# Causal mixing and two gated layers: block 0 mixed with tokens on partitions, first-block weight splits in fourths, softmax of later blocks in eight parts

**Profile.** The page is one execution under the profiler, slowest core; times in us unless marked ns, Lnnn a source line. Parts: engine busy times, 40 slices in busy tenths (PEclk is TensorE's granted clock), DMA queues, the critical chain, the costliest instruction groups (busy, mean ns, idle before and its releaser), DMA issues.

```text
span 1341.9 us, 20224 instructions
## 1 busy us (share of the span) xinstructions
PE 1221.3 (91%) x5120; PEld 968.3 (72%) x5120; DVE 1215.4 (91%) x1883; ACT 1192.0 (89%) x2195; POOL 1072.0 (80%) x779
## 2 busy tenths in 40 slices
PE   0254689999999999999999999999999999999998
PEld 0132468788888888888878888888888888888876
DVE  3778899999999999999989999999999999999932
ACT  1365799999999999999989999999999999999954
POOL 0295888979798998989788998989797988965554
PEclk9876899999999999999999999999999999999999
DMA  7861422232231222322221322322221312000000
GB/s 151 179 140 44 99 59 52 48 76 48 53 70 31 71 47 52 71 53 48 70 56 28 67 52 52 68 55 48 65 58 35 75 39 52 12 17 1 13 12 12
DMA packets 60395, 76.51 MB, mean 57 GB/s; under 512 B 13168, under 2 KB 39920, under 8 KB 59888
## 3 DMA queue, kind: packets, MB, share of 16 engines
q1 hardware_dynamic: 60272, 75.16, 25.5%
HBM read 58.61 MB, written 8.13 MB: 50 GB/s over the span
## 4 chain that ended last, share of the span: by engine, by line
PE 84%; DVE 5%; issue 3%; ACT 2%; POOL 2%; DMA 2%; SPq 1%; POOLq 0%; ACTq 0%; DVEq 0%
PE acc_a L552 9%; PE h L544 9%; PE acc_a L554 8%; PE acc_b L556 8%; PE acc_b L555 8%; PE acc_a L553 8%; PE h L548 8%; PE h L545 8%; PE h L547 8%; PE h L546 8%; DMA mix_w<-mix_weights 1%; DVE q_recip L884 1%; SPq L292 1%; DVE early L869 1%; DVE early L863 1%
## 5 line engine op out<-in xcount | busy, mean ns | idle before, releaser
L472 POOL TENSOR_TENSOR g_lo<-early,g_hi 128x512 fp32r<-128x512 f32 x256 | 334.2, 1306 | 140.0 <-ACT g_hi L714 139.9
L481 POOL TENSOR_TENSOR g_lo<-late,g_hi 128x512 fp32r<-128x512 f32 x256 | 333.9, 1304 | 24.8 <-ACT g_hi L733 24.8
L544 PE MATMUL h<-x_hi,w_in_hi 128*128 128x512 f32 x512 | 207.6, 406 | 79.0 <-DMA x_tail_lo<-tail_lo 51.5
L552 PE MATMUL acc_a<-g_hi,w_out 128*128 128x512 f32 x512 | 206.0, 402 | 37.3 <-POOL g_lo L472 33.3
L908 DVE SCALAR_TENSOR_TENSOR late<-late,h 128x512 f32<-128x512 f32 x256 | 175.2, 684 | 58.0 <-ACT late L724 56.1
L545 PE MATMUL h<-x_lo,w_in_hi 128*128 128x512 f32 x512 | 204.7, 400 | 0.0
L546 PE MATMUL h<-x_hi,w_in_lo 128*128 128x512 f32 x512 | 204.2, 399 | 0.0
L547 PE MATMUL h<-x_tail_hi,w_in_tail 128*128 128x512 f32 x512 | 204.2, 399 | 0.0
L548 PE MATMUL h<-x_tail_lo,w_in_tail 128*128 128x512 f32 x512 | 204.1, 399 | 0.0
L554 PE MATMUL acc_a<-g_lo,w_out 128*128 128x512 f32 x512 | 203.9, 398 | 0.0
L555 PE MATMUL acc_b<-g_hi,w_out 128*128 128x512 f32 x512 | 203.9, 398 | 0.0
(11 more groups left out here) (68 smaller groups left out, 2438.8 us busy)
## 6 DMA issues: line engine op xcount, KB each, us to landing
mix_w<-mix_weights SPq DMA_DIRECT2D x80, 192.0 KB
mix_w<-mix_weights SPq DMA_DIRECT2D x80, 144.0 KB
x_win<-in_x SPq DMA_DIRECT2D x16, 393.0 KB, 3.6
mix_w<-mix_weights SPq DMA_DIRECT2D x64, 96.0 KB
mix_w<-mix_weights SPq DMA_DIRECT2D x64, 72.0 KB
x_tail_hi<-tail_hi SPq DMA_DIRECT2D x64, 64.0 KB, 2.0
x_tail_lo<-tail_lo SPq DMA_DIRECT2D x64, 64.0 KB, 2.0
out_y<-late SPq DMA_DIRECT2D x16, 256.0 KB, 2.0
```

The source lines that it names most:

```text
L472: nc.gpsimd.tensor_tensor(g1_lo[p][:, :], neg_g[p], g1_hi[p][:, :].bitcast(F32), ALU.subtract).then_inc(g1_lo_ready, 1)
L481: nc.gpsimd.tensor_tensor(g2_lo[p][:, :], gate[p], g2_hi[p][:, :].bitcast(F32), ALU.subtract).then_inc(g2_lo_ready, 1)
L544: pe.matmul(out[:, :], w_hi[:, cols], hi[:, :], start=True, stop=False)
L552: pe.matmul(acc[0][:, :], w[:, c, 0:P], hi[:, :], start=first, stop=False)
```

**Old kernel.**

| | before |
|---|---|
| time, median of 3 runs | 1346.49 us (1346.09 to 1347.18) |
| profiled execution | 1343.76 us, span 1341.9 us |
| TensorE busy | 1221.3 us, 91% |
| VectorE busy | 1215.4 us, 91% |
| ScalarE busy | 1192.0 us, 89% |
| GpSimd busy | 1072.0 us, 80% |
| DMA, first four of 40 slices | 151, 179, 140, 44 GB/s |
| TensorE busy, first eight slices, tenths | 0 2 5 4 6 8 9 9 |

**Computes.**

```python
def _attn_ref(x, weight_gen):             # x 2 x 4096 x 192, weight_gen 2 x 4096 x 8 x 7
    w = weight_gen - np.max(weight_gen, axis=-1, keepdims=True)
    w = np.exp(w)
    w = w / (np.sum(w, axis=-1, keepdims=True) + 1e-09)
    x_pad = np.concatenate([np.zeros((B, K - 1, D)), x], axis=1)
    ...
    out = np.einsum('bshk,bskhg->bshg', w, x_unf)

def _moe_ref(x, w_in, w_out, a, b):       # w_in 192 x 2048, w_out 2048 x 192
    h = x @ w_in
    P = a[0] + a[1] * h + a[2] * h**2 + a[3] * h**3
    Q = 1.0 + np.abs(b[0]) * np.abs(h) + np.abs(b[1]) * h**2
    return (P / (Q + 1e-06)) @ w_out

def _moe2_ref(x, w_in, w_out):
    h = x @ w_in
    return (h * np.clip(h + 3.0, 0.0, 6.0) / 6.0) @ w_out
```

**Modification.** Block 0 is mixed with four neighbouring tokens to a partition: the softmax weights are used where they lie, VectorE mixes three of the four tokens of a partition (with sources and products partly in PSUM) and GpSimd the fourth, eight TensorE transposes turn the result, and ScalarE and VectorE split it straight out of PSUM into the operands, with no copy of the tail by DMA. The first segment, -2, is gone. The weights are split in fourths (the w_in rests on GpSimd but for the tail of w_in2, two fourths of w_in1 before the first product), and TensorE waits for one fourth at a time. The softmax of the later blocks is done in eight parts: part 0 is block 1, every later part two blocks; parts 0 and 1 come at the start, parts 2 to 7 in segments 0, 2, ..., 10. VectorE, ScalarE and GpSimd are unrolled and no longer loop. The last y tail is summed in place on the upper partitions. The host lays out the inputs accordingly and puts the tokens of block 0 back in order.

```diff
-FIRST_TOKENS = 2 * BLOCK
-PARTS = 4
+PARTS = 8
-FIRST, LAST = -2, NB
+FIRST, LAST = -1, NB
+def part_blocks(part):
+    return (1, 2) if part == 0 else (2 * part, 2 * part + 2)
...
-        ROUND_STEPS = {3: ((0, 0), (0, 1)), 7: ((1, 0), (1, 1)), 10: ((2, 0),), 11: ((2, 1),), 14: ((3, 0), (3, 1))}
-        LO_STEPS = {4: ((0, 0), (0, 1)), 5: ((0, 2), (0, 3)), 11: ((2, 0),),
-                    12: ((2, 1), (2, 2)), 15: ((3, 0), (3, 1), (3, 2))}
-        TAIL_STEPS = {8: (0, 1, 2, 3)}
+        IN1_HI = {0: (2, 3)}
+        IN1_LO = {0: (2,), 1: (3,)}
+        OUT1_HI = {1: (0, 1), 4: (2, 3)}
+        OUT1_LO = {2: (0, 1), 6: (2,), 7: (3,)}
+        IN2_TAIL_HI = {5: (0, 1, 2, 3)}
+        IN2_TAIL_LO = {7: (0, 1, 2, 3)}
+        IN2_HI = {8: (0, 1), 9: (2, 3)}
+        IN2_LO = {9: (0,), 11: (1,), 13: (2,), 15: (3,)}
+        OUT2_HI = {11: (0, 1), 18: (2, 3)}
+        OUT2_LO = {13: (0,), 15: (1,), 19: (2,), 20: (3,)}
+        def part_steps(s, at):
+            part = (s + 4) // 2
+            return {at: part} if s >= 0 and s % 2 == 0 and part < PARTS else {}
+        MAX_AT, SUB_AT, EXP_AT, SUM_AT, SCALE_AT = 7, 10, 10, 11, 14
...
 # sync queue, start
+            sp.dma_start(w_rows, gen_head[:, :]).then_inc(w_rows_loaded, 16)
+            load_gen(0)
+            sp.dma_start(x_rows, x_head[:, :, :]).then_inc(x_rows_loaded, 16)
...
+            sp.dma_start(slot0, w_in1[0:P, :]).then_inc(in1_staged, 16)
+            load_tail(w_in1, in1_tail_staged)
+            sp.wait_ge(gen_scaled, 1)
+            store_gen(0)
+            sp.dma_start(w_slot(slot2), w_half(w_out1, 0)).then_inc(out1_staged[0], 16)
...
 # sync queue, segment -1
+                    sp.wait_ge(out_lo[0], 8)
+                    sp.dma_start(slot0, w_in2[0:P, :]).then_inc(in2_staged, 16)
...
 # VectorE, block 0
-            for k in range(K):
-                mix_first_tap(k)
+            def row_product(k):
+                src = x_bank[:, k:k + ROWS, 0:D] if k + ROWS <= 8 else x_rows[:, k:k + ROWS, :]
+                wk = w_rows.rearrange("p (t h k) -> p t h k", h=H, k=K)[:, 0:ROWS, :, k:k + 1] \
+                    .to_broadcast([P, ROWS, H, G])
+                dve.tensor_tensor(by_head(rows_sum if k == 0 else row_part(k)), by_head(src), wk,
+                                  ALU.mult).then_inc(rows_mixed, 1)
...
+            dve.wait_ge(x1_first_hi, 1)
+            dve.tensor_tensor(x1[0][1][:, :], h2, x1[0][0][:, :].bitcast(F32), ALU.subtract).then_inc(x1_first_lo, 1)
...
 # TensorE
+            for part, out in enumerate((h2, h1[2])):
+                for t in range(TPP):
+                    last = pe.transpose(out[:, t * P:(t + 1) * P], mixed[:, t, part * P:(part + 1) * P], ident)
+                last.then_inc(x1_turned, 1)
...
+                        if s == -1 and c % 4 == 0:
+                            pe.wait_ge(in_lo[0], c // 4 + 1)
+                            pe.wait_ge(in1_tail_lo, c // 4 + 1)
```

More of the change, by code:

```diff
@@ L1 @@
 from contextlib import ExitStack
+from itertools import accumulate
 import concourse.bass as bass
@@ L24, with part_tokens, build_program @@
 SUB = P // H
+LINE = 16
 WIN = HALF + HALO
-FIRST_TOKENS = 2 * BLOCK
-FIRST_N = FIRST_TOKENS // SUB
-PARTS = 4
-PART_TOKENS = (TOKENS - FIRST_TOKENS) // PARTS
-PART_N = PART_TOKENS // SUB
+TPP = BLOCK // P
+PARTS = 8
 SHIFT = 6
+A_TAPS = 4
 LOOP_FROM, LOOP_BLOCKS, LOOPS = 1, 6, 2
-FIRST, LAST = -2, NB
-def build_program(nc, x, gen_first, gen_rest, w_in1, w_out1, a, b, w_in2, w_out2, y):
+FIRST, LAST = -1, NB
+def part_blocks(part):
+    return (1, 2) if part == 0 else (2 * part, 2 * part + 2)
+def part_tokens(part):
+    first, end = part_blocks(part)
+    return (end - first) * BLOCK // SUB
+def build_program(nc, x, x_head, gen_head, gen, w_in1, w_out1, a, b, w_in2, w_out2, y):
     F = w_in1.shape[1]
@@ L107, in rest_stat @@
-        def rest_stat(part):
-            start = rest_stats + (part % 2) * PART_N
-            return late[:, start:start + PART_N]
+        head = mix_w[:, :, :].rearrange("p k n -> p (k n)")
+        HEAD_W = TPP * H * K
+        HEAD_X = (HALO + TPP) * D
+        PART0 = K * BLOCK // SUB
+        sizes = [HEAD_X, HEAD_W, TPP * 2 * P, 2 * D, P, TPP * H, PART0, BLOCK // SUB, 2 * PART0, 2 * BLOCK // SUB]
+        ends = list(accumulate(sizes))
+        assert ends[-1] <= K * MIX
+        x_rows, w_rows, mixed, mix_rows, ident, stat_rows, part0_w, part0_stat, part1_w, part1_stat = [
+            head[:, end - size:end] for size, end in zip(sizes, ends)]
@@ new lines, in build_program, with gen_w, gen_stat @@
+        x_rows = x_rows.rearrange("p (t d) -> p t d", d=D)
+        mixed = mixed.rearrange("p (t d) -> p t d", d=2 * P)
+        assert ends[5] >= A_TAPS * MIX
+        part_buf = late[:, 3 * BLOCK:4 * BLOCK]
+        def gen_w(part):
+            n = part_tokens(part)
+            buf = (part0_w, part1_w)[part] if part < 2 else part_buf[:, 0:K * n]
+            return buf.rearrange("p (k n) -> p k n", k=K)
+        def gen_stat(part):
+            n = part_tokens(part)
+            return (part0_stat, part1_stat)[part] if part < 2 else part_buf[:, K * n:(K + 1) * n]
@@ new lines, in build_program, with tail_slot, tail_half, fourth @@
+        slot0 = late[:, 0:F]
+        slot1 = late[:, F:F + NW * D]
+        slot2 = mix[:, :, :].rearrange("p a n -> p (a n)")
+        def tail_slot(i):
+            half = i // 2
+            return slot1[half * D2:(half + 1) * D2, fourth(F, i % 2)]
+        def tail_half(m, i):
+            half = i // 2
+            return w_in_tail[m][half * D2:(half + 1) * D2, fourth(F, i)]
+        def fourth(n, i):
+            return slice(i * (n // 4), (i + 1) * (n // 4))
+        coef = sb("coef", [P, 7])
@@ L127, in build_program @@
-        rest_loaded = [sem(f"rest_loaded{part}") for part in range(PARTS)]
-        first_stored = sem("first_stored")
-        rest_stored = [sem(f"rest_stored{part}") for part in range(PARTS)]
+        w_rows_loaded = sem("w_rows_loaded")
+        x_rows_loaded = sem("x_rows_loaded")
+        gen_loaded = [sem(f"gen_loaded{part}") for part in range(PARTS)]
+        gen_stored = [sem(f"gen_stored{part}") for part in range(PARTS)]
         x_loaded = sem("x_loaded")
@@ L190, in build_program, with all_segments @@
         x2_tail_lo_ready = sem("x2_tail_lo_ready")
-        lo_split_pool = sem("lo_split_pool")
         def count(turn, per, block, more):
             return turn * (LOOP_BLOCKS * per) + (block * per + more)
+        def all_segments(segment):
+            for s in range(FIRST, LAST + 1):
+                segment(0, s)
         def segments(eng, segment):
@@ L282, in build_program, with gen_cols @@
         MIX_DMAS = len(MIX_ROWS)
+        GEN_ENDS = list(accumulate(K * part_tokens(part) for part in range(PARTS)))
+        def gen_cols(part):
+            return slice(GEN_ENDS[part] - K * part_tokens(part), GEN_ENDS[part])
+        ROW_STEPS = 2 * K
         @block.sync
@@ L293, in load_mix_w, with load_gen, store_gen @@
                                  src.partition_broadcast(rows)).then_inc(loaded, 16)
[L295 to L318, removed]
+            def load_gen(part):
+                sp.dma_start(gen_w(part), gen[:, gen_cols(part)].rearrange("p (k n) -> p k n", k=K)
+                             ).then_inc(gen_loaded[part], 16)
+            def store_gen(part):
+                n = part_tokens(part)
+                start = part_blocks(part)[0] * BLOCK
+                for hd in range(H):
+                    dst = mix_weights[hd, :, start:start + SUB * n].rearrange("k (s n) -> s k n", s=SUB)
+                    sp.dma_start(dst, gen_w(part)[hd * SUB:(hd + 1) * SUB, :, :]).then_inc(gen_stored[part], 16)
             def w_half(w, half):
@@ L324, in w_slot, with load_tail @@
                 return slot[:, 0:NW * D].rearrange("p (c d) -> p c d", c=NW)
[L326 to L331, removed]
+            def load_tail(w, staged):
+                for half in (0, 1):
+                    sp.dma_start(slot1[half * D2:(half + 1) * D2, 0:F // 2],
+                                 w[P:D, half * F // 2:(half + 1) * F // 2]).then_inc(staged, 16)
@@ new lines, in _ @@
+            store_gen(0)
+            sp.dma_start(w_slot(slot2), w_half(w_out1, 0)).then_inc(out1_staged[0], 16)
+            load_x(0, 1)
+            load_gen(1)
+            sp.wait_ge(x1_turned, 2)
+            sp.wait_ge(gen_stored[0], 16 * H)
+            load_mix_w(0, 1, slice(0, A_TAPS), mix_w_a)
+            sp.wait_ge(in1_tail_lo, 4)
+            load_tail(w_in2, in2_tail_staged)
+            sp.wait_ge(in_lo[0], 4)
+            sp.dma_start(w_slot(slot0), w_half(w_out1, 1)).then_inc(out1_staged[1], 16)
@@ L333, in mix_done @@
+            sp.wait_ge(gen_scaled, 2)
+            store_gen(1)
+            sp.wait_ge(gen_stored[1], 16 * H)
+            load_mix_w(0, 1, slice(A_TAPS, K), mix_w_b)
             def mix_done(turn, blk, taps):
[L335 to L338, removed]
```

(199 more changed lines are left out.)

362 lines of the change are left out of this document (146 added, 216 removed).

**Effect.** Run time went down by 2.6%.

| | before | after |
|---|---|---|
| time, median | 1346.84 us (4 runs, 1346.09 to 1349.19) | 1311.55 us (4 runs, 1308.81 to 1315.33) |
| ratio | | 0.974, 95% interval 0.9719 to 0.9761 |
| profiled execution | 1343.76 us, span 1341.9 us | 1315.33 us, span 1313.5 us |
| TensorE, VectorE busy | 1221.3, 1215.4 us | 1222.8, 1208.1 us |
| ScalarE, GpSimd busy | 1192.0, 1072.0 us | 1196.3, 1093.7 us |

The kernel became 35.3 us faster by the medians. The profiled execution of the changed kernel is the slowest of its four, so the two traces differ by less, 28.4 us of span.

What follows compares the result with a forecast made beforehand. Once both layers run, TensorE and VectorE were taken to bind together at 4.65 us a chunk step. Sum: 1346.5 - 24 (earlier first product) - 24 (fewer stalls) + 5 (later softmax parts) = 1303.5 us; predicted 1303, range 1287 to 1323 us.

Steps and rivals of the forecast that it cites:

- An earlier first product: Start of the kernel, block 0 without round trip or tail copies: first product near 27 us instead of 51.5, 24 us gained.
- VectorE's operations on 576 elements: Mixing of block 0: fourteen VectorE operations at about 0.75 us each, 10.5 us in all.
- Fewer stalls in the first chunks: From the first product to 200 us: 37 us of stalls by weight splits and softmax chains, another 24 us gained.
- 13 of them were to stay: First chunks: about 13 us of stalls stay, above all ScalarE awaiting w_in2 at chunk 8 and GpSimd nearly full in block 0.
- The later softmax parts: Six later parts in the full middle: about 2.7 us of VectorE work each, some hidden, 5 us lost in all.

**Why the prediction was right on the whole, and where it was wrong.**

The forecast was 1303 us with 1287 to 1323 us as its range; 1311.55 us was measured.

**Main cause.** The first product starts at 25.4 us instead of 51.5 us, because block 0 no longer reloads its softmax weights from memory, spread over the 24 partitions of a head, and no longer copies its tail by DMA. By the two traces VectorE begins to mix 19.1 us earlier (at 10.68 instead of 29.80 us), mixes for 11.2 instead of 14.6 us, and the first product follows 3.5 instead of 7.1 us behind. With only the mixing of block 0 and its reload cut out of the kernel before, the first product came 21.9 us earlier and the time fell by 22.3 us, to 1324.03 us. By this rate the 26 us of the change count whole, and they are most of the 35.3 us.

**An earlier first product, forecast as 24 us from a start near 27 us: right.** The pieces were nearly as sized: of VectorE's operations on 576 elements all but one took about 0.75 us, the size that the forecast took from an operation on 768.

**Fewer stalls in the first chunks, forecast as another 24 us: too large by half.** Counted by matmuls, the kernel before did 111 us of chunk steps in the 148.5 us from its first product to 200 us, so 37 us were stalls, and 13 of them were to stay. By the same count the changed kernel did 149.6 us of steps (447 matmuls) in 174.6 us, so 25 us stayed and the term was worth 12 us. The part that came true is the softmax: without the arithmetic of its four parts the kernel before ran in 1330.05 us, 16.3 us faster, and TensorE's wait for GpSimd's g_lo fell from 33.3 to 18.5 us. In the changed kernel this wait is 0.3 us. The gains of the softmax and of the start add: both cuts together gave 0.9688 of the time before, the product of the two is 0.9704.

**Why 25 us stayed: named wrongly.** ScalarE was said to wait at chunk 8 for w_in2 to land, and GpSimd to be nearly full. From 60 to 110 us ScalarE waited for no transfer, and neither TensorE (but for the 0.3 us) nor VectorE waited for GpSimd. What holds the first chunks is the rounding itself, in ScalarE's own queue between the activations that VectorE waits for. After the first product ScalarE spends 7.4 us on w_in tails, 3.5 us on w_in and 4.6 + 1.6 us on w_out, 17.1 us, where it was 2.0 + 2.0 + 3.2 = 7.2 us before; VectorE stands idle for 24.9 us up to 200 us, 19.6 us of it for this wait, which was 8.6 us before. The instructions of ScalarE around the worst place:

```profile
58.65 0.63 ACT L826 ACTIVATE early<-early 128x512 f32<-128x512 f32 x1 [0.39 <-DVE early L1019]
59.18 5.10 ACT L783 CAST w_in_tail<-late 64x512 fp32r<-64x512 f32 x8
64.31 0.60 ACT L814 ACTIVATE early<-h 128x512 f32<-128x512 f32 x1
```

Eight tail roundings in a row take 5.1 us, and VectorE, which finished at 61.1 us, starts again at 66.28 us. With 3.7 us of such roundings moved ahead of the first product, into time in which ScalarE only waited, VectorE's wait at 31 us fell from 5.33 to 1.48 us and the kernel took 1308.52 us, 3.0 us less. That is the only one of these waits that a run took away; for the others the cause is read from the trace.

Three things make up the growth from 7.2 to 17.1 us. All of w_out1 is rounded behind the first product, about 3 us that lay ahead of it before. So are two fourths of w_in1, 3.7 us. And w_in2, its tails and the rest of it, takes 7.4 us instead of 4.0, mostly because the changed kernel rounds each fourth of a tail twice, once into the lower and once into the upper 64 partitions, where the kernel before rounded it once: the eight roundings above are four fourths. The cutting up adds the least. A rounding of 512 columns takes 616 ns, of 1024 columns 1037 ns and of 2048 columns 1899 ns, so each has about 0.19 us that doesn't shrink, and one on 64 partitions costs as much as one on 128 (616 and 608 ns for 512 columns). The Trainium skill, page "VectorE: DVE Perf Modes", section "The TRN2 errata — SBUF-src ops pay a fixed extra latency per instruction", gives ScalarE 224 cycles plus one for each element from SBUF at 1.2 GHz; by it 512, 1024 and 2048 columns would take 613, 1040 and 1893 ns, and the trace agrees within 1%.

**The later softmax parts, forecast as 5 us given back: right in kind, too small.** Without the arithmetic of parts 2 to 7 the changed kernel took 1298.69 us, ratio 0.9647, so they cost 12.5 us, about 2.1 us each. The forecast let VectorE's 3% of slack hide most of about 2.7 us of work a part; in the trace a part has 3.4 us. The slack hides about 40% of that: a part takes about 8 matmuls out of its stretch, 1.9 us, as VectorE is at 98 to 99% there and TensorE waits for it. So moving the softmax gained at most 16.3 us in the start and cost 12.5 us later.

**Not foreseen: the jump of TensorE's loop.** VectorE, ScalarE and GpSimd were unrolled, TensorE not. At its one jump back it stood 3.51 us, ran at 0.54 of the full clock from 640 to 645 us, and the stretch from 600 us held 394 matmuls; unrolled, it held 423 and the kernel took 1307.52 us, 4.0 us less. This is not all a cost of the change: before, with all four engines jumping, the same stretch held 414. Without the late softmax parts the changed kernel held 414 there again, so unrolling the other three engines gained nothing at this place, and the part that falls there makes the dip deeper. It is not the only thing that does: with the softmax arithmetic taken out of the kernel before the stretch held 404, with block 0 unmixed as well 402. What sets the depth stays open.

**The sum.** By the two traces: 26.1 us from the earlier first product and 12.5 us from fewer stalls up to 200 us, less 10.2 us given back behind 200 us (the first late part falls before it), are the 28.4 us between the spans. The medians differ by 35.3 us, as the profiled execution of the changed kernel was 3.8 us above its median and that of the kernel before 3.1 us below its own. By the cut kernels: start 26, softmax out of the first chunks at most 16, late parts -12.5 give 30 us of the 35.3. The other 5 us aren't settled: each difference between two kernels is uncertain by some 3 us, and the weight splits in fourths, which were never undone alone, hide in them. The terms for the stalls and for the late parts missed by 12 and 7.5 us, both toward slower, and the start by 2 us the other way: 17 us in all, while the median lies only 8.5 us above the forecast. That it came so near is in part luck.

**What to carry to other kernels.**

Where a later stage is saturated, each microsecond taken off the time to its first unit of work is one off the end, so look there first for round trips through memory. Moving work from the start into a saturated middle pays only the difference: do not count on the idle share of the second busiest engine to hide it. Here 3.4 us of VectorE work cost about 2 us of time, though VectorE had 3% of slack. An engine that has no wait in the trace can still be what the others wait for; count what was put into its queue between the operations that feed the bottleneck, and count it twice where an operation is done once for each half of the partitions.

**What the runs showed of the hardware that was not expected.**

**VectorE took longer in three places where GpSimd was running, twice with both sources in SBUF.** The same VectorE subtraction of 512 elements took 2.70 us in the kernel before, under a GpSimd operation from 48.05 to 50.38 us, and 0.69 us with block 0 unmixed, where it began just after GpSimd's had ended. In the changed kernel the last product of the mixing, which alone reads x from SBUF and not from PSUM, took 1.31 us instead of 0.76, and a copy of 192 elements, with one source, 1.18 us, where with GpSimd idle a copy of 768 elements took 0.95 us in the kernel with block 0 unmixed. Both fall among GpSimd's splits, and so do the two additions between them, which read one source from PSUM and kept their length (1.53 us for both):

```profile
17.90 1.31 DVE L982 TENSOR_TENSOR h<-mix_w 128x576 f32<-128x576 f32 x1
19.13 1.53 DVE L998 TENSOR_TENSOR mix_w<-h,mix_w 128x576 f32<-128x576 f32 x2
20.70 1.18 DVE L1000 COPY mix_w<-mix_w 128x192 f32<-128x192 f32 x1
```

```profile
17.33 1.26 POOL L521 TENSOR_TENSOR w_in_tail<-late,w_in_tail 64x512 fp32r<-64x512 f32 x1
18.67 1.66 POOL L516 TENSOR_TENSOR w_in_lo<-late,w_in_hi 128x512 fp32r<-128x512 f32 x1
20.48 1.26 POOL L521 TENSOR_TENSOR w_in_tail<-late,w_in_tail 64x512 fp32r<-64x512 f32 x1
```

The Trainium skill, page "GPSIMD Engine Reference", section "Specifications", states that GpSimd shares its SBUF interfaces with VectorE, with contention where VectorE has two SBUF inputs; the first two of these cases agree. So the sources in PSUM are likely a part of why the mixing was as short as it was; no run put them back into SBUF.

**The longer pause was paid twice.** Before the 3.51 us pause, at the jump of its loop, TensorE's matmuls were 0.23 us apart; after it, from 641.9 to 647.0 us, they were 0.43 us apart; the granted clock was 0.50 from 642 to 646 us, the lower of its two levels, 1.2 GHz. Some 12 matmuls at the lower level cost about 2.4 us beside the pause itself. In the kernel before TensorE's longest pause at the same jump was 2.1 us, and the granted clock stayed at 1.00.
